# A four-kernel chain on one core: exponentials, masks, the product that makes x, and routing keys moved in the mixer's tile loop

**Profile.** One profiled execution on the slowest core, in us unless ns is written; L12 is line 12 of the kernel. 1 busy time (PEld: TensorE's weight loads), 2 busy tenths in 40 slices (PEclk: granted clock), 3 DMA queues, 4 the chain that ended last, 5 costly groups with the idle time before them and its releaser, 6 DMA issues.

```text
span 792.4 us, 18425 instructions
## 1 busy us (share of the span) xinstructions
PE 761.1 (96%) x6783; PEld 699.6 (88%) x6783; DVE 523.2 (66%) x1430; ACT 470.1 (59%) x1010; POOL 393.7 (50%) x468
## 2 busy tenths in 40 slices
PE   9899999999999999999999999999999999999995
PEld 8777777778789898999999899989999999999894
DVE  8679898778687678647765866586577656441431
ACT  7466665324277628763884588277728853892673
POOL 7456656544227525660655176336525660773233
PEclk9899999999999999999999999999999999999998
DMA  9999999144103121211221122202121111221000
GB/s 126 174 196 192 181 174 177 60 127 125 56 26 89 51 72 43 65 55 51 62 61 62 35 67 65 73 26 64 51 72 50 57 59 48 72 58 36 1 1 25
DMA packets 137777, 61.17 MB, mean 77 GB/s; under 512 B 104472, under 2 KB 135960, under 8 KB 137688
## 3 DMA queue, kind: packets, MB, share of 16 engines
q1 hardware_dynamic: 113368, 48.66, 26.5%
q0 software_dynamic: 2464, 7.89, 3.1%
q10 hardware_dynamic: 21856, 3.45, 3.0%
HBM read 51.67 MB, written 8.26 MB: 76 GB/s over the span
## 4 chain that ended last, share of the span: by engine, by line
PE 66%; ACT 6%; DVE 4%; issue 2%; POOL 1%; DMA 1%; ACTq 0%; SPq 0%; POOLq 0%
PE bank L1968 7%; PE bank L2063 7%; PE bank L1969 7%; PE bank L1975 7%; PE bank L2065 6%; PE bank L2064 6%; PE bank L1977 3%; PE bank L1976 3%; PE bank L2021 3%; PE bank L2023 3%; PE bank L2022 3%; PE bank L1901 2%; PE bank L2009 2%; PE bank L2006 1%; ACT unit L1821 1%
## 5 line engine op out<-in xcount | busy, mean ns | idle before, releaser
L1360 POOL TENSOR_TENSOR gl_lo<-unit,gl_hi 128x384 fp32r<-128x384 f32 x128 | 130.4, 1019 | 267.3 <-ACT gl_hi L1837 267.2
L2063 PE MATMUL bank<-Wo_hi,gl_hi 128*128 128x320 f32 x384 | 124.7, 325 | 0.6 <-POOL gl_lo L1360 0.6
L2065 PE MATMUL bank<-Wo_hi,gl_lo 128*128 128x320 f32 x384 | 118.6, 309 | 0.0
L2064 PE MATMUL bank<-Wo_lo,gl_hi 128*128 128x320 f32 x384 | 118.4, 308 | 0.0
L1801 ACT ACTIVATE hid_hi<-bank 128x384 fp32r<-128x384 f32 x64 | 31.4, 491 | 129.7 <-PE bank L1977 129.7
L1635 DVE SCALAR_TENSOR_TENSOR unit<-bank,unit 128x384 f32<-128x384 f32 x104 | 57.8, 556 | 73.7 <-ACT bank L1830 73.7
L1818 ACT ACTIVATE unit<-bank 128x384 f32<-128x384 f32 x128 | 62.2, 486 | 49.2 <-PE bank L1977 39.9
L1968 PE MATMUL bank<-x_hi,Wi_hi 128*128 128x384 f32 x224 | 80.2, 358 | 2.4 <-DVE unit L1638 1.6
L1969 PE MATMUL bank<-x_hi,Wi_lo 128*128 128x384 f32 x224 | 75.7, 338 | 0.0
L2063 PEld LDWEIGHTS bank<-Wo_hi,gl_hi 128*128 128x128 f32 x384 | 72.5, 189 | 3.1 <-POOL gl_lo L1360 3.1
L1638 DVE TENSOR_TENSOR unit<-unit,bank 128x384 f32<-128x384 f32 x128 | 70.9, 554 | 4.4
(11 more groups left out here) (303 smaller groups left out, 2044.7 us busy)
## 6 DMA issues: line engine op xcount, KB each, us to landing
stage<-in_moe_w_dram SPq DMA_DIRECT2D x32, 320.0 KB, 2.9
stage<-in_moe_w_dram SPq DMA_DIRECT2D x32, 256.0 KB, 2.6
stage<-in_moe_w_dram SPq DMA_DIRECT2D x96, 64.0 KB, 2.4
k_in<-in_k_dram SPq DMA_DIRECT2D x24, 160.0 KB, 4.4
q_in<-in_q_dram SPq DMA_DIRECT2D x24, 160.0 KB, 4.7
v_in<-in_v_dram SPq DMA_DIRECT2D x24, 160.0 KB, 4.1
x_rows<-xt SPq DMA_DIRECT2D x24, 160.0 KB, 3.6
o_in<-in_o_gate_dram ACTq DMA_DIRECT2D x21, 160.0 KB, 4.3
```

Source lines behind the costliest of these rows:

```text
L1360: nc.gpsimd.tensor_tensor(gl_lo[:, b, :], ex[:, b, :], gl_hi[:, b, :].bitcast(F32), ALU.subtract).then_inc(gl_ok, 1)
L2063: nc.tensor.matmul(acc[j][:, 0:DM], gl_hi[:, f % RG, t_], Wo_hi[:, f, :], start=(f == 0), stop=False)
L2064: nc.tensor.matmul(acc[j][:, 0:DM], gl_hi[:, f % RG, t_], Wo_lo[:, f, :], start=False, stop=False)
L2065: return nc.tensor.matmul(acc[j][:, 0:DM], gl_lo[:, f % RG, t_], Wo_hi[:, f, :], start=False, stop=(f == NF2 - 1))
```

**Old kernel.**

| | us |
|---|---|
| median of 3 runs | 794.23 (794.07 to 795.14) |
| the profiled execution | 794.11 |
| its span | 792.4 |
| busy PE / DVE / ACT / POOL in the span | 761.1 / 523.2 / 470.1 / 393.7 |
| the stretch 30 to 120 us (90 us): PE, DVE, ACT, POOL busy | 83.96 / 73.75 / 54.92 / 51.31 |

**Computes.**

```python
# mixer: batch 4, heads 8, sequence 768, head width 40
m_new = max(f_gate[t] + m, i_gate[t])
C = exp(f_gate[t] + m - m_new) * C + exp(i_gate[t] - m_new) * outer(v[t], k[t])
n = the same with k[t] alone
y[t] = sigmoid(o_gate[t]) * (C @ q[t]) / max(abs(n @ q[t]), 1)
# x: y as 3072 rows of 320
logits = x @ w_gate                     # 8 experts, 384 rows each, best logits first
out[mask] = relu(x[mask] @ w1[e]) @ w2[e]
# then for all rows
g = elu(out @ w_in)
return g @ w_out
```

**Change tried.** Four moves, all inside the mixer. ScalarE, from the third tile on, takes the exponential of the first half before it copies the keys out of PSUM and that of the second half between keys and queries; before, both came after the queries. GpSimd, from the third tile on, masks first and scales the keys afterwards. The product that makes x moves from VectorE to GpSimd for all but the last two tiles, after the masks of the tile two later; VectorE waits for the product before it overwrites yn. Last, the routing's keys of a batch are made in chunk 5 where they were made in chunk 3 (not in the last batch), and their first comparison one batch later, in chunk 0.

```diff
@@ -369,23 +369,40 @@
 
             pool.wait_ge(cols_step, 3)
 
+            def divided(g):
+                u, i = g % RING, g // RING
+                pool.wait_ge(fin_step, g * 6 + 6)
+                if g >= RING:
+                    pool.wait_ge(x_stored[u], i * 16)
+                    pool.wait_ge(xt_pe, g - RING + 1)
+                nc.gpsimd.tensor_tensor(xt[u][:, 0:DM].rearrange("p (h d) -> p h d", h=H), yn[:],
+                                        rden[:, :].unsqueeze(2).broadcast_to([P, H, D]), ALU.mult).then_inc(y_ok, 1)
+
+            def scaled_keys(b, c):
+
+                g, u, i = tile_of(b, c)
+                pool.wait_ge(tile_in[u], (i + 1) * LOADS)
+                old = before_it(b, c, RING)
+                pool.wait_ge(kw_free, RING + (states_through(*old) if old else 0))
+                nc.gpsimd.tensor_tensor(kw[u][:, :, 0:D], k_in[u][:, :, 0:D],
+                                        spread(eZ, g, H, D), ALU.mult).then_inc(kw_ok, 1)
+
             def body(b, c):
 
                 g, u, i = tile_of(b, c)
                 if own_half(b, c):
                     pool.wait_ge(cols_step, 6)
-                if c < NCH - 1:
-                    pool.wait_ge(tile_in[u], (i + 1) * LOADS)
-                    old = before_it(b, c, RING)
-                    pool.wait_ge(kw_free, RING + (states_through(*old) if old else 0))
-                    nc.gpsimd.tensor_tensor(kw[u][:, :, 0:D], k_in[u][:, :, 0:D],
-                                            spread(eZ, g, H, D), ALU.mult).then_inc(kw_ok, 1)
-
+                if c < NCH - 1 and g < 2:
+                    scaled_keys(b, c)
                 for par in range(2):
                     pool.wait_ge(w_ok, g * 2 + par + 1)
                     pool.sem_inc(pool_turn_mixer)
                     nc.gpsimd.affine_select(out=W[u][:, par], in_=W[u][:, par], compare_op=ALU.is_ge, fill=0.0, base=0,
                                             pattern=[[0, NP], [1, P]], channel_multiplier=-1).then_inc(masked_ok, 1)
+                if g >= 2:
+                    divided(g - 2)
+                if c < NCH - 1 and g >= 2:
+                    scaled_keys(b, c)
                 if 0 < c < NCH - 1:
                     pool.wait_ge(c_ok, states_through(b, c - 1))
                     nc.gpsimd.tensor_tensor(C_kept[:, :, :, :].rearrange("p n r d -> p n (r d)"),
@@ -485,6 +502,8 @@
                 nc.vector.tensor_scalar(den[:], nq, -2.0, 2.0, ALU.mult, ALU.max).then_inc(fin_step, 1)
 
                 dve.wait_ge(th_ok, g + 1)
+                if g >= 1:
+                    dve.wait_ge(y_ok, g)
                 nc.vector.scalar_tensor_tensor(out=yn[:], in0=o_th[u][:], scalar=1.0, in1=num[:, :, :, 0:D].rearrange("p n r d -> p (n r) d"),
                                                op0=ALU.add, op1=ALU.mult).then_inc(fin_step, 1)
                 dve.wait_ge(fin_step, g * 6 + 3)
@@ -492,6 +511,8 @@
                                                op0=ALU.mult, op1=ALU.max).then_inc(fin_step, 1)
                 dve.wait_ge(fin_step, g * 6 + 5)
                 nc.vector.reciprocal(rden[:], den[:]).then_inc(fin_step, 1)
+                if g < G - 2:
+                    return
                 dve.wait_ge(fin_step, g * 6 + 6)
                 if g >= RING:
                     dve.wait_ge(x_stored[u], i * 16)
@@ -517,6 +538,9 @@
             def logits(g):
                 dve.wait_ge(lg_pe, g - (G - RING) + 1)
                 nc.vector.tensor_copy(L[:, bass.ds(g, 1), :].rearrange("p o e -> p (o e)"), pL[:, 0:E]).then_inc(lg_ok, 1)
+
+            def keys_of(b):
+                return bass.ds(b * NCH, NCH), NCH, b * KEY_STEPS
 
             def body(b, c):
                 g, u, i = tile_of(b, c)
@@ -536,19 +560,18 @@
                     finish(*last)
                 if b == 0 and c == 0:
                     low_parts(1)
-                if b == 0:
-                    if c == 4:
-                        tables.early_by_vector(dve)
-                    return
-                whole, at = bass.ds(b * NCH - NCH, NCH), b * KEY_STEPS - KEY_STEPS
-                if c == 2:
+                if b == 0 and c == 4:
+                    tables.early_by_vector(dve)
+                if b > 0 and c == 2:
                     dve.wait_ge(tables.early, 4)
                     dve.wait_ge(lg_ok, b * NCH)
-                    tables.choose_start(dve, whole, NCH, at)
-                elif c == 3:
-                    tables.choose_keys(dve, whole, NCH, at)
-                elif c == 4:
-                    tables.first_compare(dve, tables.ramp1[:, :], whole, NCH, at)
+                    tables.choose_start(dve, *keys_of(b - 1))
+                if b > 0 and c == (5 if b < B - 1 else 3):
+                    tables.choose_keys(dve, *keys_of(b - 1))
+                if b > 1 and c == 0:
+                    tables.first_compare(dve, tables.ramp1[:, :], *keys_of(b - 2))
+                if b == B - 1 and c == 4:
+                    tables.first_compare(dve, tables.ramp1[:, :], *keys_of(b - 1))
 
 
             dve.wait_ge(cols_step, 3)
@@ -629,23 +652,31 @@
                                    pGT[:, 0:RING * SLOT].rearrange("p (g e) -> p g e", g=RING)[:, :, 0:E]).then_inc(lg_ok, RING)
                 nc.scalar.copy(xT[u][:], bank[0][:, 0:3 * P].rearrange("p (n t) -> p n t", n=3)).then_inc(xt_ok, 1)
 
+            def weights_of(g, u, par):
+                act.wait_ge(e_pe, g * 2 + par + 1)
+                nc.scalar.activation(W[u][:, par], pE[par], ACT.Exp).then_inc(w_ok, 1)
+
             def body(b, c):
                 g, u, i = tile_of(b, c)
                 if g >= 2:
                     out_gate(g, u, i)
+                if g >= 2:
+                    weights_of(g, u, 0)
                 if three_beside(g, u):
                     act.wait_ge(three_pe, i)
                     nc.scalar.copy(by_expert[0:RING * SLOT, :], pG[0:RING * SLOT, :]).then_inc(three_ok, 1)
                 act.wait_ge(kt_pe, g + 1)
                 nc.scalar.copy(kT[u][0:TWO], pTK[0:TWO]).then_inc(kt_ok, 1)
+                if g >= 2:
+                    weights_of(g, u, 1)
                 act.wait_ge(qt_pe, g + 1)
                 nc.scalar.copy(qT[u][0:TWO], pTQ[0:TWO]).then_inc(qt_ok, 1)
                 if g == 1:
                     high_parts(1)
                     out_gate(g, u, i)
-                for par in range(2):
-                    act.wait_ge(e_pe, g * 2 + par + 1)
-                    nc.scalar.activation(W[u][:, par], pE[par], ACT.Exp).then_inc(w_ok, 1)
+                if g < 2:
+                    weights_of(g, u, 0)
+                    weights_of(g, u, 1)
                 next_out_gates(g, u)
                 if u == RING - 1:
```

**Effect.** The kernel now needs 0.79% more time.

The changed kernel took 801.42 us, the kernel before 794.23 us: a ratio of 1.0079, 95% interval 1.0057 to 1.0101, so 0.8% slower. The forecast was 789.9 us. The two medians alone would give 1.0091; in 19 executions beside the first experiments the kernel before had a median of 794.85 us. One of the three executions of the changed kernel ran in a slow state, 1019.39 us at a granted clock of 0.65, and does not count in the ratio.

The account below looks back on a forecast made before the run. TensorE, busiest in the tile loop and busy through the experts, was taken to bound the kernel. Two thirds of its 6.5 us wait for the product would go, other terms 0: 794.2 - 4.3 = 789.9 us, range 785.8 to 794.6.

Parts of the forecast that it names:

- The change takes the product out of that chain: Tile loop: the product xt leaves VectorE's chain of scores, W and yn; VectorE loses 626 ns in 22 of 24 tiles.
- two thirds of TensorE's 6.5 us of waiting: Tile loop, before TensorE turns rows of x: gain of 4.3 us; a third left for tiles where GpSimd splits weights.
- GpSimd has the room: Tile loop: GpSimd can take the product, having stood idle 29.0 us in 100 ahead of the masks.
- The case for slower: GpSimd's in-order queue: product behind two masks 0.18 us later in 22 tiles, 3.9 us, giving 798.1 us; slower 0.14.
- ScalarE's new order: Mixer: the moved exponentials fill ScalarE's idle time before the keys' copy; put at 0.
- The routing's keys: Mixer: they only move on VectorE, which no longer binds; put at 0.

Follow-up runs that it names:

- the first experiments: Early follow-up runs, among them the changed kernel with GpSimd's product ahead of the two masks of its tile: 798.99 us, ratio 1.0048.

**Why the prediction was wrong.**

The main cause: the product that makes x was put behind the second mask in GpSimd's queue, and TensorE's turning of those rows waits for the product. TensorE's wait for the product rose from 6.5 to 12.2 us, and the last copy of turned rows, the mixer's end, began 5.9 us later. In kernels with the routing's keys left in their old tiles, the ratio to the time before was 1.0074 (1.0045 to 1.0103) with the product on GpSimd behind the masks, 1.0019 (1.0003 to 1.0034) on GpSimd ahead of them, and 1.0018 (1.0002 to 1.0034) on VectorE. So it is the place in the queue and not the engine.

- The step that failed is "The change takes the product out of that chain", on which the forecast rested that two thirds of TensorE's 6.5 us of waiting would go. The chain that TensorE waits for runs from scores through W and yn to the reciprocal, then the product, then the turning. Moving the product to another engine leaves it a link of that chain. It gained a second input instead, the mask ahead of it, which hangs on ScalarE's exponential and the copy of keys. From the end of the reciprocal to the turning, one tile took 0.83 us before and 1.18 after: the product started 0.31 us after the reciprocal had ended, and took 0.72 us for 0.49. VectorE had 7.4 us less work in 90 and the loop was no shorter for it.
- "GpSimd has the room" was read from its idle time ahead of the masks. That room was there, 27.3 us of it still from 40 to 140 us after the change, but the product stood behind it: in that tile GpSimd took up the product only when the second mask was done, 0.31 us after the reciprocal. With the product ahead of the masks and the keys in their old tiles the same idle time stood ahead of the product, 31.3 us for the reciprocal, the masks waited 1.2 us, and no wait of VectorE for them shows in the trace.
- The case for slower was named, a product behind two masks, and priced at 3.9 us by the longer instruction (22 x 0.18). The measured difference was 7.2 us. The place in the queue set it and not the instruction's length: the product was as long ahead of the masks, and TensorE's wait was 4.1 us in all there. Of the profiled 7.3 us, 1.4 came after the mixer, 1.1 of them where a short step of VectorE met a weight split on GpSimd and took 1.37 us for 0.24; the sum had no term for that.
- ScalarE's new order was put at 0. Alone it measured 1.0018 (1.0002 to 1.0034), near that. But it was not without effect: with the routing's keys in their old tiles, the product behind the masks took 830.62 us in the old order and 800.61 in the new one. So the new order gave back 30 us of a loss that the move alone would bring. Not all of that loss is the wait: in the old order the wait grew by 21.4 us and the mixer by 34.4, at a granted clock of 0.88 in the mean, against 0.97 before.
- The routing's keys were also put at 0. Their new places cost 0.05 to 0.3% by the three pairs of kernels that differ in them alone; the intervals of each pair overlap, so the size is not settled. The 0.3% is the pair with the product ahead of the masks, and goes with how often the clock fell: 7 of 10 executions with the new places took 798.36 us or more, at a mean granted clock of 0.988 to 0.990, and 2 of 12 with the old ones (798.87 and 799.57, at 0.986). One comparison in the first tile of a batch took 1.47 us beside GpSimd's scaling of the keys and held up the copy of the state.
- Even a shorter wait for the product brought no gain: 3.2 us, and 0.9 for the last two tiles, against 6.5 before, with the product ahead of the masks and old keys, a kernel that took 1.0019 and whose mixer ended 0.3 us later than before. ScalarE's wait for pieces of the experts' first weights grew from 2.4 us to 9.4 there, that for the second weights from 9.0 to 9.4; the DMA share from 24 to 150 us was 0.97, and 0.94 before. That the loads are the next limit is argued from these rows; no run here made them lighter.

VectorE's 0.24 us step that took 1.37 ended at 208.68 us, with GpSimd's 1.29 us split beside it (208.65). The Trainium skill, SBUF — State Buffer, section "SBUF: two separate sides", says that these two engines share a pair of ports as an exclusive lock, which VectorE needs in a two-port mode or with two inputs in SBUF, and that the one that comes second blocks for the other's whole instruction. The trace agrees in the length, 1.37 us, but by its recorded start (207.31, the split 207.36) the step did not come second. In three kernels of the experiments the next step started 0.06 to 0.16 us behind the split and ended within 0.05 us of it, as that rule would have it; which ports were used no run here shows. The Trainium skill, GPSIMD Engine Reference, section "4.1 Engine selection", calls a two-input elementwise operation about twice as slow on GpSimd; here the undisturbed product took 0.72 us for 0.49, a factor of 1.5.

**What to carry to other kernels.**

Before work moves to an idle engine, write down what stands ahead of it in that engine's queue and when that is released: idle time that stands ahead of its predecessors in the queue is no room for it. If the busiest engine waits for the end of a chain, ask whether the move makes that chain shorter or earlier; here taking load off the engine that the wait named did neither. Changes can lean on each other: here the new order looked worthless alone and saved 30 us beside the move.

**What the runs showed of the hardware.**

A step of VectorE on 24 elements in a partition (0.24 us) took 1.37 us beside a GpSimd operation with two inputs in SBUF. With the product ahead of the masks TensorE stood idle for 1.67 us at 78.3 us and ran at a granted clock of 0.51 from 81 to 88 us; in the kernel before the mean from 76 to 150 us was 1.00. With the product alone moved, TensorE waited 27.9 us for it in the mixer, and the granted clock from 24 to 184 us was 0.88 in the mean.
